# Squared-ReLU attention and gated feed-forward in one kernel: the last batch cut into six blocks of 480 columns and one of 256

## The chip, the core and the metric

The kernel runs on one core of one Trainium2 chip. The metric is the device time of one execution in microseconds. The kernel before takes 1626.56 us, the median of three runs (1625.53 to 1626.83).

## What is computed

```python
def _attn_ref(u, v, z):                 # u, v: (4, 3136, 256), z: (4, 3136, 64)
    scores = (1.0 / S) * np.matmul(z, z.transpose(0, 2, 1))
    attn = np.maximum(scores, 0.0) ** 2
    return u * np.matmul(attn, v)

def _moe_ref(x, w_in, conv_w, w_out):   # w_in (256, 1024), conv_w (3, 1024), w_out (1024, 256)
    h = np.maximum(x @ w_in, 0.0)
    hp = ...                            # h with one row of zeros before and after
    conv_out = sum(conv_w[k] * hp[:, k:k + S, :] for k in range(3))
    gate = 1.0 / (1.0 + np.exp(-conv_out))
    return h * gate @ w_out
```

The output of the attention is the x of the feed-forward. All data is float32.

## The kernel before

Positions of the sequence are columns everywhere, and features are partitions. Each of the 4 batches of 3136 columns is cut into 7 blocks (`WIDTHS`, line 17): batches 0 to 2 into seven of 448, batch 3 into five of 512, one of 320 and one of 256 (`TAPER`, line 16). The blocks are numbered n = 0 to 27; batch 3 is blocks 21 to 27. `WIDE`, the widest block, sets the size of the buffers attn, u_sb, x_sb, h_sb, g_sb and y_sb and of the arrays of u, z and the output in memory; the operands of the matmuls (z_mv, attn_hi and attn_lo, x_hi and x_lo, g_hi and g_lo) have a fixed pitch of 512.

Every float32 product is made of three matmuls on parts, a rounded one ("hi") and the rest ("lo"): hi by hi, hi by lo, lo by hi. ScalarE rounds, VectorE subtracts to get the rest. Most matmuls use 64 rows of the array, two of them side by side in its upper and lower half; so a half of the work on one pair of tiles is 12 matmuls, in 6 places.

A block n goes through 13 steps p (`PAIRS`), each for two tiles of 128 positions of the keys (one in the last step). A step on TensorE: the first half of `attend(n, p)` (line 375), then feed-forward matmuls that are due (`middle`), then the scores (line 356) of the step three further on (`AHEAD`), which in the last three steps belong to the next block, then the second half of `attend`, then the second halves of down projections (`end`). ScalarE takes the relu of the scores (line 524), VectorE multiplies by the scores again (line 673), ScalarE rounds (line 533), VectorE subtracts (line 681). After the last step VectorE multiplies by u (`gate_by_u`, line 690) to give x_sb, ScalarE rounds it (x_hi, line 539), and VectorE subtracts (x_lo, line 696).

The feed-forward of block m has four pairs F = 0 to 3 of feature tiles, and runs in the steps of the blocks after it. For each pair: up projection in two halves (line 397); relu into h_sb on ScalarE (562), after the copy of the columns that the convolution carries over (550); tap 0 on ScalarE (574); taps 1 and 2 on VectorE (706, 714); the sigmoid on ScalarE (580); the product with h on VectorE (720); rounding on ScalarE (588) and subtraction on VectorE (727), called "round" together; the down projection into ps_y in two halves (421). At the end ScalarE copies ps_y to y_sb ("copy y", line 595) and SP stores it. The first down projection of a block waits for the copy of the block before it, `y_ready`.

A table written out by hand says in which step each part comes: `USUAL` for all blocks, `NARROW` (line 98) for block 26 alone, and `ALONE` for block 27. `due` reads them. A table's steps count from the start of the block after m: 0 to 12 are that block's steps, and 13 to 20 are steps 0 to 7 of the one after that (`in_flight`). For block 26 steps 0 to 12 are those of block 27, and 13 and higher are steps t = 0, 1, ... of the tail, in which block 27's own feed-forward runs alone. In step t of the tail TensorE does the up projection of block 27 that is due (`up`, line 441), then a down projection of block 26 that is due, then one of block 27 (`down`, line 457; 12 matmuls of 128 rows each). ScalarE does relu and tap 0 of block 27, then what is due of block 26 (`feed`), then sigmoid and round of block 27; VectorE what is due of block 26, then taps, product and subtraction of block 27. Each engine works its instructions off in the order written. In each step `feed` on ScalarE issues round, sigmoid, tap 0, relu and copy y in this order, and on VectorE subtraction, product, tap 1 and tap 2. Four up banks (`up_bank`) serve the tail; its down projections of block 27 go to ps_s. The pieces of block 26 and 27 ahead of the down projection are kept in v_hi and v_lo, where v has been used already.

Of the kernel before, what the change touches and what calls it, by code (L numbers as in the profile page):

```python
# [12 lines left out]
UPPER, LOWER = slice(0, HALF), slice(HALF, P)  # L13
BATCHES, SEQ, MODEL, QK = 4, 3136, 256, 64
FF, TAPS = 1024, 3
EVEN, TAPER = (448,) * 7, (512,) * 5 + (320, 256)
WIDTHS = EVEN * 3 + TAPER
WIDE = max(WIDTHS)
HALO = TAPS // 2
# [59 lines left out]
def piece_columns(kind, k):  # L79
# [16 lines left out]
    "copy y": {20: 0},  # L96
}
NARROW = {
# [5 lines left out]
    "gate": {5: 0, 7: 1, 9: 2, 11: 3},  # L104
    "round": {6: 0, 8: 1, 10: 2, 12: 3},
    "down": {8: 0, 10: 1, 12: 2, 13: 3},
    "copy y": {14: 0},
}
ALONE = {
    "up": {0: 0, 1: 1, 2: 2, 3: 3},  # L110
# [750 lines left out]
```

## Time and profile before

| | us |
|---|---|
| median of three runs | 1626.56 |
| profiled execution | 1625.19 |
| its span in the trace | 1623.4 |
| TensorE matmul busy | 1601.8 (99%) |
| VectorE busy | 1378.3 (85%) |
| ScalarE busy | 1169.5 (72%) |
| GpSimd busy | 35.8 (2%) |

The span is the time from the first to the last instruction in the trace. Busy time of TensorE is modelled, since matmuls overlap. Of the chain that ended last, TensorE has 94% and VectorE 4%. The clock that TensorE was granted is full in all 40 slices of the page but for the last stretch of the kernel, which the rows below show by the microsecond.

### The profile page before, as it was taken

To read this page: it belongs to the slowest core of one execution; us is meant where nothing else is said; L and a number is where in the kernel's file an instruction comes from. 1 tells how busy PE (TensorE), PEld (TensorE's weight loads), DVE (VectorE), ACT (ScalarE), POOL (GpSimd) and SP (SyncE) were. 2 spreads that over 40 slices of the span, in tenths; PEclk is the share of its full clock that TensorE was granted. 3 is DMA by queue.
4 is the path that set the end of the run, shared out by engine and by line. 5 is a ranking of instruction groups with operands and counts; after the bars stand their busy time and mean duration, and the time that the engine had idled before them with its cause. 6 is when DMAs were issued, how large, how long until landed. Compare 5 with 4: busy or idle time off the path is not lost.

```text
span 1623.4 us, 37668 instructions
## 1 busy us (share of the span) xinstructions
PE 1601.8 (99%) x15600; PEld 1550.9 (96%) x15600; DVE 1378.3 (85%) x1904; ACT 1169.5 (72%) x2014; POOL 35.8 (2%) x28
## 2 busy tenths in 40 slices
PE   7999999999999999999999999999999999999997
PEld 6999999999999999999999999999999999999997
DVE  6798888899988888889988888888998888888886
ACT  6776777777777777777777767777877666667775
POOL 4300000000000000000000000000000000000000
PEclk9999999999999999999999999999999999999999
DMA  4100000112000000011200000002110000000000
GB/s 137 59 18 13 18 30 30 51 38 70 16 19 30 30 13 19 30 51 45 66 29 13 19 30 13 24 25 69 53 44 32 13 21 17 17 31 14 13 22 29
DMA packets 29257, 53.16 MB, mean 33 GB/s; under 512 B 2720, under 2 KB 18464, under 8 KB 29088
## 3 DMA queue, kind: packets, MB, share of 16 engines
q1 hardware_dynamic: 29088, 50.76, 9.7%
q8 instruction: 124, 2.03, 0.5%
q14 instruction: 45, 0.37, 0.1%
HBM read 37.89 MB, written 12.85 MB: 31 GB/s over the span
## 4 chain that ended last, share of the span: by engine, by line
PE 94%; DVE 4%; ACT 1%; issue 0%; DMA 0%; POOL 0%; ACTq 0%; SPq 0%
PE ps_av L375 49%; PE ps_h L397 16%; PE ps_y L421 15%; PE ps_s L356 13%; DVE attn_lo L681 1%; DVE attn L673 1%; PE ps_s L457 0%; ACT attn_hi L533 0%; DVE g_sb L720 0%; DVE g_sb L714 0%; DVE x_sb L690 0%; DVE g_sb L706 0%; ACT attn L524 0%; DVE v_lo L757 0%; PE ps_h L441 0%
## 5 line engine op out<-in xcount | busy, mean ns | idle before, releaser
L524 ACT ACTIVATE attn<-ps_s 128x448 f32<-128x448 f32 (+3 forms) x700 | 344.4, 543 | 431.7 <-PE ps_s L356 431.6
L375 PE MATMUL ps_av<-attn_lo,v_hi 64*128 64x448 f32 (+3 forms) x2744 | 633.2, 363 | 2.4 <-DVE x_sb L690 2.1
L375 PE MATMUL ps_av<-attn_hi,v_hi 64*128 64x448 f32 (+3 forms) x2744 | 628.4, 361 | 0.0
L375 PE MATMUL ps_av<-attn_hi,v_lo 64*128 64x448 f32 (+3 forms) x2744 | 628.0, 361 | 0.0
L673 DVE SCALAR_TENSOR_TENSOR attn<-ps_s,attn 128x448 f32<-128x448 f32 (+3 forms) x700 | 405.0, 618 | 170.0 <-ACT attn L524 167.0
L681 DVE TENSOR_TENSOR attn_lo<-attn,attn_hi 128x896 fp32r<-128x896 f32 (+4 forms) x364 | 385.9, 1060 | 56.9 <-ACT attn_hi L533 31.4
L375 PEld LDWEIGHTS ps_av<-attn_lo,v_hi 64*128 64x128 f32 x2744 | 360.2, 184 | 15.7 <-issue 4.4
L375 PEld LDWEIGHTS ps_av<-attn_hi,v_hi 64*128 64x128 f32 x2744 | 361.8, 185 | 6.4
L375 PEld LDWEIGHTS ps_av<-attn_hi,v_lo 64*128 64x128 f32 x2744 | 361.5, 184 | 6.7
L533 ACT ACTIVATE attn_hi<-attn 128x896 fp32r<-128x896 f32 (+4 forms) x364 | 336.8, 925 | 0.0
L356 PE MATMUL ps_s<-z_mv,z_hi 64*128 64x448 f32 (+3 forms) x1400 | 318.0, 366 | 9.2 <-DVE z_lo L757 5.4
L421 PE MATMUL ps_y<-g_hi,w_hi 64*128 64x448 f32 (+2 forms) x832 | 206.5, 368 | 0.0
L421 PE MATMUL ps_y<-g_hi,w_lo 64*128 64x448 f32 (+2 forms) x832 | 204.3, 366 | 0.0
L421 PE MATMUL ps_y<-g_lo,w_hi 64*128 64x448 f32 (+2 forms) x832 | 204.2, 366 | 0.0
L397 PE MATMUL ps_h<-x_hi,w_lo 64*128 64x448 f32 (+2 forms) x864 | 199.8, 363 | 0.0
L397 PE MATMUL ps_h<-x_lo,w_hi 64*128 64x448 f32 (+2 forms) x864 | 199.6, 363 | 0.0
L397 PE MATMUL ps_h<-x_hi,w_hi 64*128 64x448 f32 (+2 forms) x864 | 199.5, 363 | 0.0
L356 PEld LDWEIGHTS ps_s<-z_mv,z_hi 64*128 64x128 f32 x1400 | 176.4, 185 | 16.4 <-DVE attn L673 5.8
L356 PE MATMUL ps_s<-z_mv,z_lo 64*128 64x448 f32 (+3 forms) x700 | 175.8, 365 | 0.0
L706 DVE SCALAR_TENSOR_TENSOR g_sb<-h_sb,taps,g_sb 128x448 f32<-128x448 f32 (+4 forms) x218 | 141.2, 689 | 0.0
L714 DVE SCALAR_TENSOR_TENSOR g_sb<-h_sb,taps,g_sb 128x448 f32<-128x448 f32 (+4 forms) x218 | 140.1, 684 | 0.0
L574 ACT ACTIVATE g_sb<-h_sb,taps 128x448 f32<-128x448 f32 (+4 forms) x218 | 134.3, 669 | 0.0
(87 smaller groups left out, 1718.4 us busy)
## 6 DMA issues: line engine op xcount, KB each, us to landing
raw<-v_all SPq DMA_DIRECT2D x48, 256.0 KB, 2.9
u_sb<-u_win SPq DMA_DIRECT2D x21, 448.0 KB, 3.7
out<-y_sb SPq DMA_DIRECT2D x18, 448.0 KB, 2.9
z_raw<-z_win SPq DMA_DIRECT2D x21, 224.0 KB, 3.7
raw<-z_all SPq DMA_DIRECT2D x12, 256.0 KB, 3.3
u_sb<-u_win SPq DMA_DIRECT2D x5, 512.0 KB, 3.5
out<-y_sb SPq DMA_DIRECT2D x5, 512.0 KB, 2.6
raw<-w_all SPq DMA_DIRECT2D x8, 256.0 KB, 2.7
```

What stands on the lines that cost most here:

```text
L356: done = mm(ps_s[:, e, 0:WIDTHS[n]], w[rows, at:at + P], z_mv[rows, n % 2, z, 0:WIDTHS[n]], start=k == 0, stop=k == 2)
L375: done = mm(ps_av[:, c, 0:WIDTHS[n]], v[rows, j * MODEL + c * P:j * MODEL + (c + 1) * P], a[rows, 2 * slot(n, p) + e, 0:WIDTHS[n]], start= ...
L397: done = mm(ps_h[:, e, 0:WIDTHS[m]], w[rows, at:at + P], x[rows, c, 0:WIDTHS[m]], start=k == 0 and not second, stop=k == 3 * CM - 1 and se ...
L421: done = mm(ps_y[:, c, 0:outputs(m)], w[rows, at:at + P], g[rows, e, 0:outputs(m)], start=F == 0 and e == 0 and k == 0 and not second, sto ...
L524: act.activation(attn[:, slot(n, p), e, 0:WIDTHS[n]], ps_s[:, e, 0:WIDTHS[n]], ACT.Relu, scale=1.0 / SEQ / SEQ).then_inc(relu_ready, 1)
L533: act.activation(attn_hi[:, at:at + k, 0:WIDTHS[n]], attn[:, slot(n, p), 0:k, 0:WIDTHS[n]], ACT.Copy).then_inc(attn_rounded, 1)
L574: act.activation(gated(m, f // 2)[:, f % 2, 0:outputs(m)], h_sb[:, f, 0:outputs(m)], ACT.Copy, scale=taps[:, 0, f:f + 1]).then_inc(tap0_re ...
L673: dve.scalar_tensor_tensor(a, ps_s[:, e, 0:WIDTHS[n]], 0.0, a, ALU.max, ALU.mult).then_inc(attn_ready, 1)
L681: dve.tensor_tensor(attn_lo[:, at:at + k, cols], attn[:, slot(n, p), 0:k, cols], attn_hi[:, at:at + k, cols].bitcast(F32), ALU.subtract).t ...
L706: dve.scalar_tensor_tensor(g, h_sb[:, f, HALO:HALO + outputs(m)], taps[:, 1, f:f + 1], g, ALU.mult, ALU.add).then_inc(tap1_ready, 1)
L714: dve.scalar_tensor_tensor(g, h_sb[:, f, 2 * HALO:2 * HALO + outputs(m)], taps[:, 2, f:f + 1], g, ALU.mult, ALU.add).then_inc(conv_ready, 1)
```

## The change

The last batch is cut into six blocks of 480 and one of 256 columns. With the widest block `WIDE` goes from 512 to 480. In `NARROW` the pairs of block 26 follow each other by three steps instead of two, so that its last parts (step 13 and higher) fall into the tail: the third down projection in its step t = 1, the fourth in t = 3, the copy of y in t = 4.

```diff
-EVEN, TAPER = (448,) * 7, (512,) * 5 + (320, 256)
+EVEN, TAPER = (448,) * 7, (480,) * 6 + (256,)
...
 NARROW = {
-    "up first": {1: 0, 3: 1, 5: 2, 7: 3},
-    "up second": {2: 0, 4: 1, 6: 2, 8: 3},
-    "tap0": {3: 0, 5: 1, 7: 2, 9: 3},
-    "tap1": {3: 0, 5: 1, 7: 2, 9: 3},
-    "tap2": {4: 0, 6: 1, 8: 2, 10: 3},
-    "gate": {5: 0, 7: 1, 9: 2, 11: 3},
-    "round": {6: 0, 8: 1, 10: 2, 12: 3},
-    "down": {8: 0, 10: 1, 12: 2, 13: 3},
-    "copy y": {14: 0},
+    "up first": {1: 0, 4: 1, 7: 2, 10: 3},
+    "up second": {2: 0, 5: 1, 8: 2, 11: 3},
+    "tap0": {3: 0, 6: 1, 9: 2, 12: 3},
+    "tap1": {3: 0, 6: 1, 9: 2, 12: 3},
+    "tap2": {4: 0, 7: 1, 10: 2, 13: 3},
+    "gate": {5: 0, 8: 1, 11: 2, 14: 3},
+    "round": {6: 0, 9: 1, 12: 2, 15: 3},
+    "down": {9: 0, 12: 1, 14: 2, 16: 3},
+    "copy y": {17: 0},
 }
```

## Rows read from the trace of the kernel before

**Rows 1.** The page, busy time and share of the span:
```profile
PE 1601.8 (99%) x15600; PEld 1550.9 (96%) x15600; DVE 1378.3 (85%) x1904; ACT 1169.5 (72%) x2014; POOL 35.8 (2%) x28
```
**Rows 2.** Waits of TensorE, 1100 to 1624 us: in total, times, longest:
```profile
PE ps_s L457 <- DVE v_lo L727: 3.8, 1, 3.8
PE ps_y L421 <- ACT y_sb L595: 1.5, 1, 1.5
PE ps_h L441 <- DVE x_lo L696: 1.3, 1, 1.3
```
**Rows 3.** Stretches: length, busy time of PE, PEld, DVE, ACT, POOL, clock, DMA:
```profile
844.30:901.00 56.70, 56.70 (x565) 55.86 (x562) 47.96 (x67) 40.27 (x70) 0.00 (x0) 1.00 0.06 22
...
1186.60:1508.40 321.80, 321.78 (x2805) 307.84 (x2807) 268.95 (x339) 224.29 (x353) 0.00 (x0) 1.00 0.06 22
1508.40:1558.00 49.60, 49.60 (x564) 47.67 (x562) 42.97 (x67) 36.49 (x70) 0.00 (x0) 1.00 0.07 22
1558.00:1597.10 39.10, 37.48 (x547) 35.96 (x544) 33.45 (x62) 28.44 (x65) 0.00 (x0) 1.00 0.06 22
...
1600.70:1623.40 22.70, 15.59 (x108) 14.55 (x108) 12.67 (x26) 12.46 (x34) 0.00 (x0) 0.92 0.08 27
```
**Rows 4.** Line 690 near 844 and 901 us, durations and starts:
```profile
L690 DVE TENSOR_TENSOR x_sb<-ps_av,u_sb x2: 615/616/618, 844.3 to 844.8; 128x448 f32<-128x448 f32 x2
...
L690 DVE TENSOR_TENSOR x_sb<-ps_av,u_sb x2: 611/614/617, 901.0 to 901.6; 128x448 f32<-128x448 f32 x2
```
**Rows 5.** Line 375, first matmuls of blocks 21, 26 and 27:
```profile
L375 PE MATMUL ps_av<-attn_lo,v_hi x2: 466/480/493, 1186.6 to 1186.6; 64*128 64x512 f32 x2
...
L375 PE MATMUL ps_av<-attn_lo,v_hi x2: 301/304/307, 1508.4 to 1508.5; 64*128 64x320 f32 x2
...
L375 PE MATMUL ps_av<-attn_lo,v_hi x2: 279/279/279, 1558.0 to 1558.0; 64*128 64x256 f32 x2
```
**Rows 6.** The chain: start, us, what (blocks 26, 27 and tail):
```profile
1538.20 1.76 PE ps_av L375 x24
...
1559.26 1.42 PE ps_av L375 x24
...
1612.09 2.96 PE ps_s L457 x12
...
1615.19 1.70 PE ps_s L457 x12
```
**Rows 7.** Timeline around copy y and block 27's end: start, us, instruction, [idle before]:
```profile
1586.02 1.02 ACT L595 ACTIVATE y_sb<-ps_y 128x1024 f32<-128x1024 f32 x1
...
1587.18 0.42 PE L421 MATMUL ps_y<-v_hi,w_hi 64*128 64x320 f32 x2 [1.53 <-ACT y_sb L595]
...
1597.10 0.30 PE L421 MATMUL ps_y<-v_hi,w_hi 64*128 64x320 f32 x2
...
1600.65 0.38 PE L441 MATMUL ps_h<-x_hi,w_hi 128*128 128x256 f32 x1 [1.28 <-DVE x_lo L696]
```
**Rows 8.** The chain where VectorE holds it, blocks of 448 and tail:
```profile
1174.16 1.00 DVE g_sb L720
1175.16 1.19 DVE g_sb L706 x2
...
1610.03 0.80 DVE attn L714 x2
1610.83 0.60 DVE attn L720
```
**Rows 9.** Timeline of ScalarE, first relu and tap 0 of the tail:
```profile
1601.66 0.21 ACT L550 ACTIVATE h_sb<-h_sb 128x4 f32<-128x4 f32 x1 [1.16 <-PE ps_h L441]
...
1602.65 0.90 ACT L574 ACTIVATE attn<-h_sb,taps 128x258 f32<-128x258 f32 x2
```
**Rows 10.** Waits of all engines, 1598 to 1624 us:
```profile
DVE attn L706 <- ACT attn L574: 3.8, 3, 1.8
```
**Rows 11.** Stretches in the tail, columns as in rows 3:
```profile
1612.00:1613.00 1.00, 0.91 (x4) 0.91 (x5) 1.00 (x4) 1.00 (x3) 0.00 (x0) 0.50 0.00 0
```

## The prediction

> **What bounds the kernel now.** I read the page first: TensorE is busy for 99% of the span of 1623.4 us [rows 1]. So what counts is how long its stream of matmuls is and where it has gaps. The waits of TensorE, second, show few in the last 524 us: 3.8 us before the down projections of the last block, 1.5 us before a down projection that waits for ScalarE's copy of y, 1.3 us before the last up projections [rows 2]. The table of stretches, third, gives the length of the stream. The chain of waits and the timeline, last, price one matmul of each width and VectorE's work in the tail.
>
> The unit below is a **slot**: two 64-row matmuls side by side in the array (in the tail, one 128-row matmul). A block takes 186 slots of attention (12 steps of 3 score and 12 attend slots, a last step of 6) and 96 of feed-forward, 282 in all. 24 matmuls in the chain are 12 slots: 1.76/12 = 0.1467 us at 320 columns, 1.42/12 = 0.1183 at 256 [rows 6]. At 448 columns one block, from one x_sb to the next [rows 4], takes 56.70 us [rows 3], 56.70/282 = 0.2011. Blocks 21 to 25, between first attend matmuls [rows 5], take 321.8 us [rows 3] and hold 120 slots of 448, 9 of 320 (scores go three steps ahead) and 1281 of 512: (321.8 - 24.13 - 1.32)/1281 = 0.2313. Both include small stalls. No slot of 480 is in the trace. At 448's price per column it is 0.2155, at 512's 0.2169; the middle of the two neighbours is 0.2162, which I take.
>
> **The change, part by part.** Scores, attention, up and down projections keep their matmul counts; the columns move.
>
> (a) Blocks 21 to 25. New: 120 x 0.2011 + 1290 x 0.2162 = 303.0 us instead of 321.8, -18.8; block 21's first 9 score slots, in block 20, give 0.1 more: -18.9.
>
> (b) Block 26, 480 instead of 320 wide. New: 273 x 0.2162 + 9 x 0.1183 = 60.1 instead of 49.6: +10.5. After it the up projection of block 26 needs x_lo; today this is ready shortly before, and the pieces of the chain (x_sb, x_hi, x_lo) are half as wide again. +0.2 (bounds 0 and 1.0). Sum +10.7.
>
> (c) Block 27 up to its last attend. Old work: 177 x 0.1183 + 24 x 0.2313 + 72 x 0.1467 = 37.0 in 39.1 us. Of the 2.0 left, 1.7 is the stall where block 26's first down projection follows its last up at once and finds ScalarE's copy of block 25's y unfinished (the copy starts at 1586.02, the matmul at 1587.18 [rows 7]). The new table puts this down projection in step 9, not 8, and the copy stays in step 7. A whole step of TensorE, some 3 us, then covers a copy of 1.0 us, so the stall goes; without that cover it is the same 1.7. Next late there is nothing: the round of the same columns is done at step 6. Block 26 sends 48 up and 12 down slots here, block 25 24: 20.9 + 84 x 0.2162 + 0.3 = 39.4: +0.4.
>
> (d) Last attend to last block's first up. From 1597.10 to 1600.65 [rows 7] is 3.55 us: 12 down slots of 320, then the wait for x_lo. VectorE reached x_sb late because the fourth gate of block 26 stood in front of it. In the new table that gate is step 14, in the tail; step 11 has the third, whose inputs are ready a step and more earlier. The x chain alone is 2.3 us (two x_sb, x_hi, x_lo). Twelve slots of 480 and the turn cost 2.6 + 0.25 = 2.85 and cover it. -0.7 (bounds -0.7 and +0.5, if VectorE is again late).
>
> TensorE thus enters the tail 8.5 us earlier, at about 1592.1. Of this 3.5 us is only postponed: the tail gets 24 down slots of 480 instead of 12 of 320.
>
> (e) The tail, from the first up on, T = 0. Now it takes 22.7 us [rows 3]: the four ups and block 26's last down are through at 7.5, VectorE's chain lets the first down start at 11.4, and four downs follow. VectorE per 2 x 480 columns, continued from rows of 448 and 258: a tap pair 1.26 (1.19 and 0.80), a gate product or split 1.07 (1.00 and 0.60) [rows 8]. Added to its tail: tap2, gate and split of block 26's fourth pair, 1.26 + 1.07 + 1.07 = 3.4 us. It is free at about 1.7, once the first taps of that pair are done. ScalarE has the last block's first relu and tap0 out at 2.8 (the old trace: carry 1.0 after the first up, tap0 pair at 2.0 [rows 9]). VectorE then: tap2 of the old pair to 2.95; taps of F0 to 4.6; it waits for ScalarE, whose sigmoid for the old pair stands behind the tap0 of F1, until 5.5; gate product of the old pair to 6.6; taps F1 to 8.2; gate F0 8.8; split of the old pair 9.05 to 10.1; taps F2 11.7; gate F1 and split F0 12.9; taps F3, gate F2, split F1 15.7; gate F3, split F2, split F3 17.6. That is 14.6 us of work and 0.8 of waiting after 2.2.
> TensorE: up 0 and 1 to 2.8; third down of block 26 to 5.4; up 2 and 3 to 8.3; the fourth down waits for its split and runs 10.15 to 12.75, which lies beside VectorE's queue; down F0 12.95 to 14.6; down F1 at 15.8; the others at today's spacing, 1.83 and 1.83, and 1.7 for the last. It ends at 21.15, where today it ends at 19.85: +1.3. The y of block 26 is copied at 12.8 to 13.8 on ScalarE, in front of its sigmoid of F3, which waits for its taps until 14.5 anyway; its store is behind the one of block 25 on SP's queue and has 7 us until the last copies need it. The bounds of (e): 0, if the added VectorE work falls into waits like today's (3.8 us in all for ScalarE's tap0 [rows 10]), and +4.6, all 3.4 us and a slow down projection: the first one now takes 2.96 and the next 1.70 us [rows 6], because the granted clock is 0.50, the 1.2 GHz level [rows 11], after a gap of 3.8 us. The new gaps are each under 2.2 us, so I count 2.4 GHz; were it low again for F0, F1's wait would hide most of it.
>
> (f) Buffers that follow the widest block (attn, x_sb, u_sb, g_sb, y_sb, h_sb) shrink, so their addresses change in every block; all matmul operands keep their pitch of 512. Cost taken as nothing, the same operands being read. Bounds: one nanosecond either way in each of the 21 x 282 = 5922 slots, 5.9 us either way.
>
> **Sum:** -18.9 + 10.7 + 0.4 - 0.7 + 1.3 = -7.2. The profiled execution took 1625.19 us (its span and 1.8 around it), so 1618.0 for one like it; the median of the runs, 1626.56, is 1.4 above that: 1619.3.
>
> The row says that a column costs 0.449 ns at 448 and 0.452 at 512 [rows 3]. The Trainium skill, in "TensorE: Matmul & The Clock Gate", section "Back-to-back issue gap", has a full-clock matmul cost its columns over 2.4 GHz and a small constant: the widest matmul is then the cheapest per column, which speaks against cutting 512 down. The trace disagrees with it. By the page's slope 480 would cost 0.2011 + 0.0133 = 0.2144, an estimate by that page, and the sum would be 3.0 us lower.
>
> **Rivals.**
> *Only 512 is dear.* From 320 to 448 the slope is (0.2011 - 0.1467)/128 = 0.425 ns a column; 480 by it is 0.2147. With 1659 slots of 480 before the tail: -2.5, 1616.8. For: each of the three narrower widths fits it. Against: no reason in the trace why the step lies between 480 and 512.
> *The tail pays everything.* (e) at +4.6: 1622.6. For: the last block's gates queue behind block 26's on two engines in order. Against: today's waits there absorb some.
> *VectorE becomes the bound in block 27.* A heavy step asks 2.34 of feed-forward and 1.3 of attention, 3.65 us, of it, while TensorE needs 3.1 in a step with one up half. If each of the five heavy steps stalled 0.6 and the tail paid 3.3 more, 1625.6, no change. Against: over steps 0 to 9 it is 30.5 against 33.3, and scores run three steps ahead.
> *Slower: the new addresses.* If (f) slows the 21 even blocks, 1.2 ns a slot eats the gain; at 2 ns it is 1619.3 + 11.8 = 1631.1. For: addresses of ScalarE's and VectorE's operands do move. Against: the matmuls' own layout stays, and VectorE has 15% spare there (47.96 of 56.70 busy [rows 3]). It decides only if the period of an even block exceeds 57.0 us.
>
> **Chances.** Forecast 0.57, only 512 dear 0.15, tail pays everything 0.13, VectorE bound 0.09, slower 0.06. The range, 1616.5 to 1623.2, holds the first three and leaves out the other two. A measurement tells 0.2%, 3.3 us, from no change. Faster 0.57 + 0.15 + 0.13 = 0.85, same 0.09, slower 0.06.
>
> **What would show it.** The even blocks keep 56.7 us between x_sb; blocks 21 to 25 take 303 us and block 26 60; no wait for y_sb in block 27, and none or a short one for the last x_lo; the fourth down of block 26 waits about 1.9 us for its split; from the first up to the end 24 us, at full clock. Wrong would be: a 480 slot under 0.2150 or over 0.2175, a new wait of over 1 us in blocks 21 to 27, or a tail under 22.5 or over 26.

## The result and the profile after

The changed kernel takes 1623.69 us (median of 20 runs, 1622.32 to 1624.57), the kernel before 1626.61 (20 runs): a ratio of 0.9985, 95% interval 0.9978 to 0.9991. It is faster by 2.9 us where 7.3 were forecast, and it lies above the range. Its profiled execution took 1623.46 us with a span of 1621.7. That of before is 1.4 us under its own median, that of after 0.2, so the two traces show only 1.7 us of the difference.

TensorE's waits after, 1100 to 1622 us, beside [rows 2]:

```profile
PE ps_y L457 <- DVE v_lo L727: 1.9, 1, 1.9
PE ps_h L441 <- DVE x_lo L696: 1.5, 1, 1.5
...
```

Two more of 0.2 us each follow. The wait for y_sb is gone and that of 3.8 us has become one of 1.9. The one for x_lo, 1.3 before, was to go and is 1.5.

Stretches after, columns as in [rows 3], from block 21's first attend: blocks 21 to 25, block 26, block 27 to its last attend, on to the last block's first up, the tail; last, one even block:

```profile
1186.40:1490.50 304.10, 304.10 (x2793) 292.64 (x2795) 256.07 (x336) 214.04 (x350) 0.00 (x0) 1.00 0.07 23
1490.50:1552.60 62.10, 62.10 (x575) 60.27 (x574) 50.73 (x70) 42.37 (x72) 0.00 (x0) 1.00 0.06 20
1552.60:1592.30 39.70, 39.65 (x524) 39.03 (x522) 33.30 (x56) 28.80 (x60) 0.00 (x0) 1.00 0.06 21
1592.30:1596.90 4.60, 3.06 (x26) 2.05 (x22) 2.52 (x4) 2.71 (x4) 0.00 (x0) 1.00 0.00 2
1596.90:1621.70 24.80, 19.64 (x120) 17.33 (x120) 17.83 (x32) 15.77 (x39) 0.00 (x0) 0.93 0.08 31
844.30:901.00 56.70, 56.70 (x565) 55.50 (x562) 47.97 (x67) 40.27 (x70) 0.00 (x0) 1.00 0.07 22
```

Blocks 25 and 26 are equally wide, so the bound between the first two rows is only about; their sum, 366.2 us, is between two changes of width. Against before:

| stretch | before | after | measured | forecast |
|---|---|---|---|---|
| start of block 21 | 1186.6 | 1186.4 | -0.2 | -0.1 |
| blocks 21 to 26 | 371.4 | 366.2 | -5.2 | -8.1 |
| block 27 to its last attend | 39.1 | 39.7 | +0.6 | +0.4 |
| on to the first up of block 27 | 3.6 | 4.6 | +1.0 | -0.7 |
| tail | 22.7 | 24.8 | +2.1 | +1.3 |
| span | 1623.4 | 1621.7 | -1.7 | -7.2 |

So three terms are off: the price of 480 columns, the way to the last x_lo, the tail. The first is in the chain after (start, us, what; 24 matmuls are 12 slots, beside [rows 6]):

```profile
1222.37 2.61 PE ps_av L375 x24
```

2.61/12 = 0.2179 us a slot, where I took 0.2162 and gave 0.2169 as the upper end.

The second is in the same chain, further on:

```profile
1592.17 0.56 ACT h_sb L562
1592.74 0.90 ACT g_sb L580
...
1593.66 0.04 DVE g_sb L720
1593.69 1.04 issue
1594.73 0.76 DVE x_sb L690 x2
...
1596.18 0.70 DVE x_lo L696
...
1596.92 1.68 PE ps_h L441 x12
```

The last attend is over at 1592.3, x_sb starts at 1594.73. In front of it stand the relu (L562), the third sigmoid (L580) and its product (L720). The timelines of VectorE and ScalarE say why the sigmoid is so late. Its tap 2 (L714) was done at 1590.8, but ScalarE sat idle 3.25 us in front of a relu that waits for an up projection:

```profile
1589.44 1.34 DVE L714 SCALAR_TENSOR_TENSOR g_sb<-h_sb,taps,g_sb 128x480 f32<-128x480 f32 x2
...
1591.46 0.21 ACT L550 ACTIVATE h_sb<-h_sb 128x4 f32<-128x4 f32 x1 [3.25 <-PE ps_h L397]
1591.70 1.03 ACT L562 ACTIVATE h_sb<-ps_h 128x480 f32<-128x480 f32 x2
1592.62 1.01 ACT L580 ACTIVATE g_sb<-g_sb 128x960 f32<-128x960 f32 x1
```

In block 27 `step` takes the relus first, not in `feed`'s order, and the new table puts the fourth relu and the third sigmoid into the same step 11.

The third, the tail, in the chain after:

```profile
1606.20 1.17 DVE v_lo L727
...
1607.41 4.44 PE ps_y L457 x12
...
1611.88 0.02 ACT y_sb L595
...
1612.75 0.63 ACT g_sb L580
...
1615.58 1.68 PE ps_s L457 x12
```

and in the stretches of the tail:

```profile
1606.00:1608.00 2.00, 0.59 (x2) 0.51 (x3) 1.80 (x3) 1.97 (x8) 0.00 (x0) 0.96 0.00 0
1608.00:1610.00 2.00, 2.00 (x6) 1.67 (x5) 2.00 (x5) 1.91 (x5) 0.00 (x0) 0.50 0.00 0
```

In this execution the granted clock falls to 0.50, the 1.2 GHz level, after a wait of 1.9 us, and block 26's fourth down projection takes 4.44 us, the third, before the wait, 2.62. ScalarE's copy of y waits for its end, and the last sigmoid of block 27 stands behind the copy.

### The profile page after: what moved, and what is told of

The parts are those of the page before. It is cut to its first block, busy times and chain, and to the rows that moved or that the text cites. A ratio compares the mean times of both kernels' runs of the same rounds, so it can differ in the third digit from the quotient of the medians.

```text
span 1621.7 us, 37644 instructions
## 1 busy us (share of the span) xinstructions
PE 1603.5 (99%) x15588; PEld 1553.7 (96%) x15588; DVE 1378.9 (85%) x1904; ACT 1169.5 (72%) x2014; POOL 36.1 (2%) x28
## 4 chain that ended last, share of the span: by engine, by line
PE 95%; DVE 3%; ACT 1%; issue 1%; DMA 0%; POOL 0%; SPq 0%; ACTq 0%
PE ps_av L375 50%; PE ps_h L397 16%; PE ps_y L421 15%; PE ps_s L356 13%; DVE attn_lo L681 1%; DVE attn L673 1%; PE ps_y L457 0%; DVE g_sb L720 0%; ACT attn_hi L533 0%; DVE x_sb L690 0%; DVE v_lo L757 0%; DVE g_sb L706 0%; DVE g_sb L714 0%; ACT attn L524 0%; PE ps_s L457 0%
## 5 line engine op out<-in xcount | busy, mean ns | idle before, releaser
L524 ACT ACTIVATE attn<-ps_s 128x448 f32<-128x448 f32 (+2 forms) x700 | 344.3, 543 | 429.6 <-PE ps_s L356 429.5
L375 PE MATMUL ps_av<-attn_lo,v_hi 64*128 64x448 f32 (+2 forms) x2744 | 633.6, 363 | 2.3 <-DVE x_sb L690 2.0
L375 PE MATMUL ps_av<-attn_hi,v_hi 64*128 64x448 f32 (+2 forms) x2744 | 629.8, 361 | 0.0
L375 PE MATMUL ps_av<-attn_hi,v_lo 64*128 64x448 f32 (+2 forms) x2744 | 628.6, 361 | 0.0
L673 DVE SCALAR_TENSOR_TENSOR attn<-ps_s,attn 128x448 f32<-128x448 f32 (+2 forms) x700 | 405.4, 619 | 169.0 <-ACT attn L524 166.3
L356 PE MATMUL ps_s<-z_mv,z_hi 64*128 64x448 f32 (+2 forms) x1400 | 318.9, 365 | 9.2 <-DVE z_lo L757 5.4
L397 PE MATMUL ps_h<-x_lo,w_hi 64*128 64x448 f32 (+1 forms) x864 | 199.9, 363 | 0.0
L397 PE MATMUL ps_h<-x_hi,w_lo 64*128 64x448 f32 (+1 forms) x864 | 199.8, 363 | 0.0
L397 PE MATMUL ps_h<-x_hi,w_hi 64*128 64x448 f32 (+1 forms) x864 | 199.6, 363 | 0.0
L706 DVE SCALAR_TENSOR_TENSOR g_sb<-h_sb,taps,g_sb 128x448 f32<-128x448 f32 (+3 forms) x218 | 141.3, 690 | 0.0
L714 DVE SCALAR_TENSOR_TENSOR g_sb<-h_sb,taps,g_sb 128x448 f32<-128x448 f32 (+3 forms) x218 | 140.2, 685 | 0.0
```

The costliest lines, as they stand in the source:

```text
L356: done = mm(ps_s[:, e, 0:WIDTHS[n]], w[rows, at:at + P], z_mv[rows, n % 2, z, 0:WIDTHS[n]], start=k == 0, stop=k == 2)
L375: done = mm(ps_av[:, c, 0:WIDTHS[n]], v[rows, j * MODEL + c * P:j * MODEL + (c + 1) * P], a[rows, 2 * slot(n, p) + e, 0:WIDTHS[n]], start= ...
L397: done = mm(ps_h[:, e, 0:WIDTHS[m]], w[rows, at:at + P], x[rows, c, 0:WIDTHS[m]], start=k == 0 and not second, stop=k == 3 * CM - 1 and se ...
L524: act.activation(attn[:, slot(n, p), e, 0:WIDTHS[n]], ps_s[:, e, 0:WIDTHS[n]], ACT.Relu, scale=1.0 / SEQ / SEQ).then_inc(relu_ready, 1)
L673: dve.scalar_tensor_tensor(a, ps_s[:, e, 0:WIDTHS[n]], 0.0, a, ALU.max, ALU.mult).then_inc(attn_ready, 1)
L706: dve.scalar_tensor_tensor(g, h_sb[:, f, HALO:HALO + outputs(m)], taps[:, 1, f:f + 1], g, ALU.mult, ALU.add).then_inc(tap1_ready, 1)
```

## The experiments

All times are medians, each beside runs of the kernel before on the same chip (1626.6; 1625.6 for the last two, `width_probe2` and `mixed_relu`).

**What a slot costs.** The changed kernel with other widths:

```diff
-EVEN, TAPER = (448,) * 7, (480,) * 6 + (256,)
+EVEN, TAPER = (448,) * 7, (448, 464, 480, 512, 496, 480, 256)
```

> The changed kernel, with batch 3 cut into blocks of 448, 464, 480, 512, 496, 480 and 256 columns: one trace with the price of a slot (two 64-row matmuls side by side) at each width, and 480 beside buffers sized for 512. Theory A (a step just above 448: a slot costs its columns over 2.4 GHz plus 13.4 ns up to 448 and plus about 18 ns above): attend slots of 0.200 at 448, 0.211 at 464, 0.218 at 480, 0.225 at 496, 0.231 at 512 us. Theory B (smooth rise of the overhead from 448 to 512): 0.200, 0.208, 0.216, 0.224, 0.231. Theory C (480 is dear only because the buffers of ScalarE and VectorE were laid out for 480): 480 comes at 0.216 or less here, since the buffers are 512 wide.

The letters A, B and C stand for other theories in the second experiment below. It took 1623.34 us (one run). Its chain, for the blocks of 464, 480 and 496 columns:

```profile
1250.86 2.52 PE ps_av L375 x24
...
1314.10 2.62 PE ps_av L375 x24
...
1434.14 2.72 PE ps_av L375 x24
```

A slot is 0.210, 0.218 and 0.227 us. The buffers are 512 wide here and 480 costs the same: theory C falls. B wanted 0.208 at 464 and 0.216 at 480, and A's 0.211 and 0.218 are close. The overhead over the columns at 2.4 GHz is 16.7, 18.3 and 20 ns, and 13.7 at 448 (2.405/12). A second cut of batch 3 went to both sides of 448:

```diff
-EVEN, TAPER = (448,) * 7, (480,) * 6 + (256,)
+EVEN, TAPER = (448,) * 7, (440, 452, 456, 512, 512, 494, 270)
```

> Batch 3 in blocks of 440, 452, 456, 512, 512, 494 and 270 columns, for the price of an attend slot just below and just above 448. Theory A (a step directly above 448): 440 columns 0.197 us (its columns over 2.4 GHz and 13.4 ns), 452 at 0.205 and 456 at 0.207, as 464 had 0.211. Theory B (448 alone is cheap, being a multiple of 64): 440 carries the overhead of the wide ones too, 0.201. Theory C (a rise with width, from 448 on): 440 at 0.197, 452 at 0.202 and 456 at 0.205.

It took 1622.07 us (one run). Its chain, for 440, 452, 456 and 494 columns:

```profile
1197.04 2.40 PE ps_av L375 x24
...
1253.76 2.46 PE ps_av L375 x24
...
1311.39 2.49 PE ps_av L375 x24
...
1497.76 2.69 PE ps_av L375 x24
```

0.200, 0.205, 0.2075 and 0.224 us: 440 columns cost as much as 448. So it is not a step above 448 (theory A) or a rise from there (C). 448 is cheap between its neighbours (B): its overhead is 13.7 ns, at 440, 452, 456, 464 and 494 it is 17 to 18. My number for 440 under B, 0.201, is missed by 1 ns, that under A by 3. The reason that B gives, a multiple of 64, is not shown: 512 is one too, and its overhead is 16 to 20 ns. Between 320 columns (13.3 ns) and 440 nothing was measured.

**The same columns at cheap widths.**

```diff
-EVEN, TAPER = (448,) * 7, (480,) * 6 + (256,)
+EVEN, TAPER = (448,) * 7, (512,) * 3 + (448,) * 3 + (256,)
```

> The changed kernel with three blocks of 512 and three of 448 columns instead of six of 480: the same columns, the same number of slots, the same table. Theory (a slot above 448 columns carries some 4 to 5 ns more than at 448): three fewer blocks pay it. 282 slots x (3 x 0.2314 + 3 x 0.2011 - 6 x 0.2182) = -3.3 us in blocks 21 to 26, 359 to 363 us instead of 366; in all about 1620.4. Block 26 has 448 columns, so VectorE's part in the tail is 0.2 us shorter too. Rival (the price per column is the same at all widths from 448, and the blocks of 480 were slow for another reason, such as the position in the batch): 1623.7.

1620.43 us, ratio 0.9960 (0.9947 to 0.9972): 3.3 us less than the changed kernel, as expected, but not all where I put it. Blocks 21 to 26:

```profile
1187.80:1552.20 364.40, 364.37 (x3368) 350.83 (x3370) 307.78 (x405) 257.51 (x422) 0.00 (x0) 1.00 0.07 22
```

That is 1.8 us less than 366.2. Another 1.4 are in block 27, where block 26's 60 up and down slots and block 25's last 24 are now of 448 columns. The tail takes 23.9 us, 0.9 less. Part of this is the width; the rest is the clock, which this time stays at 1.00 behind the wait of 1.9 us. Against that, block 21 starts 1.4 us later than in the trace of the changed kernel, 1187.8 instead of 1186.4. That is not the edit's doing. From 57 us on, long before anything that was changed, the clock is low for some 3.3 us (`mixed` first, then the changed kernel):

```profile
57.00:61.00 4.00, 4.00 (x27) 4.00 (x27) 2.94 (x4) 2.19 (x5) 0.00 (x0) 0.59 0.56 172
...
57.00:61.00 4.00, 4.00 (x41) 4.00 (x43) 3.20 (x5) 3.55 (x6) 0.00 (x0) 1.00 0.55 172
```

The block that this falls in, number 1, takes 53.3 us instead of 51.7. The traces of `width_probe`, `up_early` and `table_only` have it too (0.57 to 0.58), the others do not. So below I compare traces from block 21 on, and whole kernels by the medians.

**The relu in front of the sigmoid.** First I moved the up projection:

```diff
-    "up first": {1: 0, 4: 1, 7: 2, 10: 3},
-    "up second": {2: 0, 5: 1, 8: 2, 11: 3},
+    "up first": {1: 0, 4: 1, 7: 2, 9: 3},
+    "up second": {2: 0, 5: 1, 8: 2, 10: 3},
```

> The changed kernel with the fourth up projection of block 26 in steps 9 and 10 instead of 10 and 11. Theory: the last x_lo is late because ScalarE's relu of that up projection, first in its order in step 11, holds the third sigmoid, this the product on VectorE, and this x_sb, which starts 2.4 us after the last attend. Without it x_sb starts within 0.3 us of the last attend, TensorE waits for x_lo under 0.3 instead of 1.5 us, and the kernel takes 1.2 to 1.8 us less than the changed one: about 1622. Rival (VectorE's queue, not ScalarE's relu, makes x_sb late): the wait of 1.5 us stays.

1626.01 us, ratio 0.9997 (0.9988 to 1.0006), slower than the changed kernel; the wait for x_lo is 1.9 us. By the number it speaks for the rival. The chain shows that the same thing happened one step earlier:

```profile
1592.03 0.56 ACT h_sb L562
1592.60 0.31 ACT attn_hi L533
...
1592.93 0.43 DVE attn_lo L681
1593.36 1.27 DVE g_sb L714 x2
...
1594.65 1.01 ACT g_sb L580
```

The relu stands first in step 10 now, with the last rounding of the attention behind it, and behind that the last subtraction, tap 2 and the sigmoid: a longer queue than before. That explains 0.4 us, not the 2.3 between the medians. In the tail of this trace the clock is low already between 1600 and 1604 us (0.62 and 0.53 over two microseconds each), so that the second up projection takes 2.56 us (1.41 in the changed kernel) and the third down projection 2.99 (2.62): the tail is 0.8 us longer. The rest of the 2.9 us between the two traces lies before block 21 (1.3, the low clock from 57 us on) and in block 27. Then I left the table and changed the order of step 11 on ScalarE:

```diff
+RELU_LAST = 11
...
                     first_tap(m, 2 * F + 1)
-                if n < BLOCKS - 1:
+                if n < BLOCKS - 1 or p == RELU_LAST:
                     relu_pairs(n, p)
...
             def step(n, p):
-                if n == BLOCKS - 1:
+                if n == BLOCKS - 1 and p != RELU_LAST:
                     relu_pairs(n, p)
```

> The changed kernel; in step 11 of block 27 ScalarE takes the relu of block 26's fourth up projection behind the third sigmoid instead of first. Theory (the relu, which waits for the up projection at the end of the step, holds sigmoid, product and x_sb behind it): the sigmoid then starts at the end of tap 2, x_sb within 0.5 us of the last attend instead of 2.5 us, TensorE waits under 0.3 us for x_lo instead of 1.5 us, and all behind it comes 1.5 us earlier: 1622.2. Rival (VectorE is late by itself, the order on ScalarE is nothing): 1623.7, x_lo as late as now.

1621.51 us, ratio 0.9969 (0.9958 to 0.9981), 2.2 us less than the changed kernel. ScalarE:

```profile
1590.02 1.01 ACT L581 ACTIVATE g_sb<-g_sb 128x960 f32<-128x960 f32 x1 [2.60 <-DVE g_sb L715]
...
1591.16 1.04 ACT L563 ACTIVATE h_sb<-ps_h 128x480 f32<-128x480 f32 x2
```

The sigmoid now waits for its own input and runs before the relu. TensorE's waits from 1100 us on are two, and none is for x_lo:

```profile
PE ps_y L458 <- DVE v_lo L728: 1.9, 1, 1.9
PE ps_av L376 <- DVE x_sb L691: 0.2, 1, 0.2
```

The rival falls: VectorE is in time when ScalarE lets it. The way from the last attend to the last block's first up is 1.6 us shorter in the trace, as expected; the tail is the same 24.8 us, low clock included. The other 0.8 us between the two traces lie before block 21 (1185.6 instead of 1186.4), so not all of the 2.2 is the edit's.

**The clock in the tail.**

```diff
+FILLERS = 14
...
             def down(m, F):
...
+                if m == BLOCKS - 2 and F == FP - 1:
+                    pe.wait_ge(h_ready, (m + 1) * FT + 4)
+                    for _ in range(FILLERS):
+                        mm(ps_s[:, 0, 0:WIDTHS[-1]], w_hi[:, 0:P], x_hi[:, 0, 0:WIDTHS[-1]], start=True, stop=True)
                 pe.wait_ge(gated_split, m * FP + F + 1)
```

> The changed kernel with 14 additional matmuls of 256 columns (1.7 us at full clock), written to a bank of the scores that nobody reads, in front of the wait of the fourth down projection of block 26 in the tail. Theory: the wait of 1.94 us there leaves TensorE at 1.2 GHz for that down projection (4.44 us instead of 2.62), ScalarE's copy of y waits for its end, and ScalarE's last sigmoid stands behind the copy. With the gap filled the clock stays at 1.00, the down projection takes 2.6 us, and the kernel takes 0.8 to 1.5 us less than the changed one: 1622.2 to 1622.9. Rival 1 (the slow down projection lies beside VectorE's chain, which sets the end): the clock stays up and the time is 1623.7. Rival 2 (the clock was already on its way down before the gap): the down projection stays slow.

1622.92 us, ratio 0.9981 (0.9972 to 0.9989), 0.8 us less than the changed kernel, with intervals that overlap. The trace is as expected. The matmuls leave a wait of 0.3 us, the clock stays at 1.00, the down projection's matmuls start 0.22 us apart at 2.4 GHz (0.40 at 1.2), and the tail takes 24.0 us instead of 24.8:

```profile
1607.10 0.49 PE L462 MATMUL ps_y<-v_hi,w_hi 128*128 128x480 f32 x1 [0.30 <-DVE v_lo L732]
1607.42 0.38 PE L462 MATMUL ps_y<-v_lo,w_hi 128*128 128x480 f32 x1
...
1596.70:1620.70 24.00, 19.71 (x134) 17.69 (x134) 17.72 (x32) 15.96 (x39) 0.00 (x0) 1.00 0.08 32
```

But one trace does not show that the matmuls kept the clock up. `width_probe` has the changed kernel's table and the same last two widths, 480 and 256, and no such matmuls; behind a wait of 1.95 us at the same place its clock stays full:

```profile
1607.74 0.49 PE L457 MATMUL ps_y<-v_hi,w_hi 128*128 128x480 f32 x1 [1.95 <-DVE v_lo L727]
...
1608.00:1610.00 2.00, 2.00 (x10) 1.73 (x10) 2.00 (x6) 1.91 (x6) 0.00 (x0) 1.00 0.00 0
```

`mixed` (1.9 us) and `width_probe2` (2.0) are like it, `relu_last` (1.9) and `mixed_relu` (1.8) like the changed kernel. So the fall is a matter of the execution. What speaks for the matmuls is the mean clock of all runs: it is 1.000 in 6 of 11 with them, in 1 of 20 without. The runs at 1.000 took 1622.1 to 1622.9 us with them and 1622.3 without, those below 1.000 took 1623.8 to 1624.0 and 1623.3 to 1624.6. Where the clock was low in the five others with the matmuls, no trace shows. What the low clock costs in the tail is the difference of 24.8 to 24.0 or, in `width_probe`, 24.3: 0.5 to 0.8 us, while the down projection itself is 1.8 us longer. Rival 2, a clock on its way down before the gap, is not supported by the three full-clock traces, but it is not excluded.

**Each part alone.** The kernel before with `(480,) * 6 + (256,)` and the old table:

```diff
-EVEN, TAPER = (448,) * 7, (512,) * 5 + (320, 256)
+EVEN, TAPER = (448,) * 7, (480,) * 6 + (256,)
```

> The kernel before with the new widths alone; block 26 still takes two steps for each pair, and its fourth down projection alone is in the tail. My account: blocks 21 to 26 take the 366.2 us of the changed kernel; the wait for y_sb in block 27 is still there and the down projections of 480 columns are in block 27 (12 slots more than with the new table, 2.6 us), while the tail is shorter by the third down projection and by the slow fourth one. VectorE has all four pairs of block 26 to finish in block 27. About 1624 to 1626 us. Rival (the table is worth nothing, the gain is the widths' alone): 1623.7, as the changed kernel.

1629.20 us (ten runs, 1627.95 to 1632.22), ratio 1.0020 (1.0011 to 1.0030): slower than before, and outside what I expected. Blocks 21 to 26 are those of the changed kernel (366.3 us). Block 27 is not:

```profile
1552.60:1597.20 44.60, 42.68 (x545) 40.97 (x543) 37.09 (x61) 32.13 (x64) 0.00 (x0) 1.00 0.05 18
1597.20:1602.60 5.40, 3.11 (x29) 2.07 (x26) 3.55 (x6) 2.45 (x3) 0.00 (x0) 1.00 0.00 2
```

50.0 us to the first up against 44.3 after. Four pairs of 480 columns in the 256-wide steps are too many at two steps a pair: in the chain the last 15 us before that up are VectorE's and ScalarE's.

The opposite, the old widths with the new table:

```diff
-EVEN, TAPER = (448,) * 7, (480,) * 6 + (256,)
+EVEN, TAPER = (448,) * 7, (512,) * 5 + (320, 256)
```

> The kernel before with the new table alone: widths 512 five times, 320, 256. The wait for the copy of y in block 27 (1.5 us) goes; the third down projection of block 26 (1.8 us) and its fourth tap 2, product and split move to the tail, where VectorE's chain is some 2.6 us longer; the fourth relu of block 26 holds x_sb as it does with the new widths. About 1624.5 to 1626.5. Rival (the table is what made the kernel faster, whatever the widths): 1623.7 or less.

1623.38 us, ratio 0.9981 (0.9972 to 0.9989): the rival's number. The table alone gives all that the change gives:

```profile
1559.10:1594.70 35.60, 35.57 (x523) 34.22 (x521) 29.98 (x56) 26.17 (x60) 0.00 (x0) 1.00 0.07 24
1594.70:1598.50 3.80, 2.23 (x27) 1.70 (x23) 2.26 (x5) 2.25 (x5) 0.00 (x0) 1.00 0.00 0
1598.50:1621.30 22.80, 16.32 (x120) 15.09 (x120) 15.85 (x32) 14.29 (x38) 0.00 (x0) 0.99 0.08 27
```

Blocks 21 to 26 take the 371.4 us of before. Block 27 is 3.5 us shorter than before, the way to the up 0.2 longer, and the tail 0.1: VectorE's added 2.6 us of work, which I expected to see at the end, mostly fell into what it and TensorE waited for. The clock has its part in this. There was no slow down projection here (clock 0.99 over the stretch), where the kernel before has one of 2.96 instead of 1.70 us on its chain [rows 6].

**All of it.** `combined` has the widths of `mixed`, the order of `relu_last` and the matmuls of `fillers`; `mixed_relu` leaves the matmuls out.

> All three together: 512, 512, 512, 448, 448, 448, 256; the relu of the fourth up projection behind the third sigmoid in step 11 of block 27; 14 matmuls that nobody reads ahead of the fourth down projection of block 26. If the three causes add: 1623.7 - 3.3 - 1.5 - 0.8 = 1618.1. If the matmuls that fill the gap gain nothing once x_lo is early: 1618.9.

> The combined kernel without the 14 filling matmuls: widths 512, 512, 512, 448, 448, 448, 256 and the relu of the fourth up projection behind the third sigmoid. If the filling still gains here what it gained in the changed kernel (0.8 us): 1619.0. If it gains nothing: 1618.2. The clock of the fourth down projection of block 26 in the tail should be low again, 0.50.

`combined` took 1618.23 us (ratio 0.9948, 0.9935 to 0.9962) and `mixed_relu` 1618.18 (0.9956, 0.9942 to 0.9970). Both beat both kernels. The gains of widths and order add: 3.3 and 2.2 from 1623.7 are 1618.2. That the sum comes out to a tenth is luck in part, since only 1.6 of the 2.2 was in the stretch that the order changes. The filling matmuls add nothing that these runs can tell: by the times 0.0, by the ratios, each to the kernel before in its own group (1626.6 and 1625.6), 1.3 us, and the intervals overlap. The clock was low without them:

```profile
1604.00:1606.00 2.00, 2.00 (x6) 1.32 (x4) 2.00 (x6) 0.73 (x2) 0.00 (x0) 0.50 0.00 0
```

With them the tail's 24.1 us are 0.4 less than without, but in this trace block 21 starts 0.9 us later (1187.2 instead of 1186.3). The rest of their 0.8 us is open.

## Why the prediction was wrong

The direction was right. The gain was 2.9 us instead of 7.3. By the steps as the prediction put them:

**The price of 480 columns ("the middle of the two neighbours is 0.2162"), in (a) and (b): wrong, 2.8 us.** The bounds on which I built the range, the neighbours' prices per column, did not hold the value: it is 0.2179 in the chain and 0.2182 with small stalls (61.53 us between x_sb starts, over 282). So a column costs 0.455 ns at 480, more than at either neighbour (0.449 and 0.452). The probes show why the interpolation failed: 448, the only width in the trace between 320 and 512 apart from its 450s, is itself the exception there. 1659 slots x 0.0020 us is 3.3 us. 1563 of them are in blocks 21 to 26, 3.1 us; less the 0.2 that (b) had set aside for a wait and the 0.1 that came earlier, 2.8 us show up to block 27. The rival "only 512 is dear" was wrong for the same reason, and the wrong way. Its argument that each narrower width fits the slope was loose, too: 0.425 ns a column gives 0.1195 at 256, where the chain has 0.1183. Rows that could have warned me are in the chain of the kernel before, a down projection of 450 columns beside an up projection of 448 (12 matmuls are 6 slots):

```profile
854.69 1.20 PE ps_h L397 x12
...
858.91 1.23 PE ps_y L421 x12
```

The Trainium skill's rule ("TensorE: Matmul & The Clock Gate", "Back-to-back issue gap"), which the page gives for isolated matmuls, makes 0.2144 at 480, an estimate by that page, and is further off: from 448 to 452 a slot grows by 4.6 ns where its 2.4 GHz slope gives 1.7.

**(c), the wait for y: right.** The wait is gone, the stretch is 0.6 longer where I said 0.4 (my own 39.4 is 0.3 over 39.1). `table_only` shows it from the other side: the same widths, no wait, block 27 shorter by 3.5 us, 1.8 of it the down projection that went to the tail.

**(d), the way to x_lo ("VectorE reached x_sb late because the fourth gate of block 26 stood in front of it. [...] step 11 has the third, whose inputs are ready a step and more earlier"): wrong, 1.7 us.** The inputs were ready 1.5 us before the last attend was over, less early than I said but in time; the sigmoid was not free to run. I took ScalarE's order in block 27 from `feed`, where relus come late, and overlooked `step`, which takes them first there. `relu_last` shows the cause: one swap of order and the wait goes, with 1.6 us of this stretch and 2.2 of the median.

**(e), the tail: 0.8 us off.** The order of events and VectorE's chain were right: the fourth split of block 26 was forecast to end 10.1 us after the first up and ended at 10.4, the wait was forecast as 1.9 and is 1.9. "I count 2.4 GHz" was wrong for the profiled execution: after that wait the clock was low, the down projection took 4.4 us instead of 2.6, and the copy of y behind it delayed the last sigmoid. I had priced this only as a delay of the following down projection, not through ScalarE's queue. The size is 0.5 to 0.8 us: with the clock up the tail is 24.0 us in `fillers`, my forecast, and 24.3 in `width_probe`. The step rested on gaps "each under 2.2 us"; waits of 1.8 to 2.0 us at this place were followed by either level, so the gap's length alone does not decide, and what does is open.

**(f), the addresses: right.** An even block takes 56.7 us before and after.

**Of the rivals**, "the tail pays everything" is half right (+2.1 of its +4.6), and "VectorE becomes the bound in block 27" holds for the new widths with the old table (`widths_only`, slower by 2.6 us), not with the new one. So the change is one that helps (the table, -3.2 us) and one that, given the table, is worth nothing (the widths, +0.3 us, within the noise): blocks 21 to 26 gain 5.2 us by them, and block 27 (4.1), its x (0.8) and the tail (2.0, of which 0.5 to 0.8 is the clock) give it back. I had not separated the two.

## What to carry to other kernels

Don't interpolate the price of a matmul between widths that the trace happens to have; run one kernel with a ladder of widths first, since a tuned kernel may sit on the cheap one. When work is rescheduled by a table, write down each engine's real order in the step, waits included, and look for an instruction that waits for the end of the step standing in front of one that the end of the block needs. Before a difference between two traces is given to an edit, compare them where the edit can't reach. A tail that has gaps takes work for nothing until the work's queue, not its engine time, meets the chain.

## What was unexpected of the hardware

- 448 columns are cheap: a slot of two 64-row float32 matmuls takes 0.1183 us at 256, 0.1467 at 320, 0.2000 at 440, 0.2004 at 448, 0.205 at 452, 0.210 at 464, 0.218 at 480, 0.227 at 496, 0.229 to 0.233 at 512. Per column 480 is dearer than both 448 and 512. What sets this is open.
- At the same place in the tail, behind a stretch in which TensorE was busy, a wait of 1.8 to 1.9 us was followed by the 1.2 GHz level in the changed kernel (for 3.4 us by the granted clock of 1606 to 1612, matmuls of 480 columns 0.40 us apart instead of 0.22), in `relu_last` and in `mixed_relu`. One of 1.9 to 2.0 us was not in `width_probe`, `width_probe2` and `mixed`, nor one of 1.4 us in `table_only`.
- Four of the twelve traces (`width_probe`, `up_early`, `mixed`, `table_only`) have a granted clock of 0.57 to 0.59 between 57 and 61 us, in a part of the kernel that no edit touches. TensorE is busy in all of these 4 us, and the wait for x_sb just before them, 1.5 us, is the same in `mixed` and in the changed kernel, where the clock stays full. Block 1 takes 1.6 us longer for it. What sets it off is open.
